# Turning two of twelve softmax tiles by a DMA transpose in 16-bit halves, in a clustered-attention mixer

### What does this kernel compute?

```python
# q, k, v: (2, 8, 768, 64); centroids: (8, 16, 64); all float32
mask = argmax(q_n . c_n)[:, :, :, None] == argmax(k_n . c_n)[:, :, None, :]
scores = np.where(mask, scale * q @ k.T, -1e9)
attn = np.exp(scores - max(scores)); attn /= attn.sum(-1) + 1e-9
x = attn @ v                                   # -> (2, 768, 512)
u = x + token_mlp(x);  x2 = u + channel_mlp(u) # relu inside both
th = x2 @ w_theta
u2 = x2 + tok_r @ (x2 * cos(th)) + tok_i @ (x2 * sin(th))
out = u2 + relu(u2 @ w_ch)
```

### What was edited?

From the second pair on, tiles 3 and 9 of the twelve are not turned on PE. ACT writes their exponentials into `prob_x`; POOL copies the low and high 16-bit halves apart (128x1536 16-bit elements), SP starts one DMA transpose, and POOL joins the halves into all six blocks of `pt`. The six transposes of such a tile on PE and its two evictions (ACT, DVE) are gone. The tile-3 result is used by the second `weighted_v` of the pair, the tile-9 result by the fourth, which runs at the start of the next pair. In POOL's order the tile-3 split stands between the roundings and subtractions of the next q and k; in SP's order the tile-9 transpose stands before the load of the q and k two pairs ahead. `x2_tok`, unused in this stage, lends the buffers. The loads of two weight chunks start after pair 5 and not after pair 0, and weight splits move between pairs; arg-max steps 0 to 2 stand later on DVE, denominators are no longer tied to an eviction, and loops of SP and POOL over the pairs are unrolled.

```diff
+TURNED = (3, 9)
+def turned_tiles(p, s):
+    return len(TURNED) * (p + s // 12 - 1) + sum(x < s % 12 for x in TURNED)
...
+            def turn_tile(p, s):
+                n = turned_tiles(p, s)
+                sp.wait_ge(s_p_halves, n + 1)
+                if n:
+                    sp.wait_ge(s_pt_x, n)
+                sp.dma_start_transpose(p_halves_t, p_halves).then_inc(s_p_halves_t, 16)
...
                     load_v(p, 1)
+                if not first:
+                    turn_tile(p, 3)
                 sp.wait_ge(s_score, 12 * p + 6)
                 stack(p + 1, 0)
                 sp.wait_ge(s_pv, 4 * p + 2)
                 load_v(p + 1, 0)
                 oh_in(p + 1, 0)
+                if not first:
+                    turn_tile(p, 9)
                 if not last:
                     sp.wait_ge(s_sims, p + 3)
                     load_qk(p + 2)
...
+            def split_tile(p, s):
+                n = turned_tiles(p, s)
+                pool.wait_ge(s_exp, 12 * p + s + 1)
+                if n:
+                    pool.wait_ge(s_p_halves_t, 16 * n)
+                pool.tensor_copy(p_halves.rearrange("p (h n) -> p h n", h=2),
+                                 prob_x.bitcast(U16).rearrange("p (n h) -> p h n", h=2)).then_inc(s_p_halves, 1)
+            def join_tile(p, s):
+                half, t = s // HT % 2, s % HT
+                pool.wait_ge(s_p_halves_t, 16 * (turned_tiles(p, s) + 1))
+                pool.wait_ge(s_pv, 4 * p + s // HT - 1)
+                pool.tensor_copy(pt[:, half, :, t * P:(t + 1) * P].bitcast(U16).rearrange("p k (q h) -> p h k q", h=2),
+                                 p_halves_t.rearrange("p (h k) q -> p h k q", h=2)).then_inc(s_pt_x, 1)
...
                 rounded(pair_s[:, 0, 0, :], raw[:, 0, :], [P, S]).then_inc(s_qk_split, 1)
+                if not first:
+                    split_tile(p, 3)
+                pool.wait_ge(s_qk_split, 4 * p + 6)
                 for i in range(2):
                     pool.tensor_tensor(pair_s[:, i, 1, :], raw[:, i, :], pair_s[:, i, 0, :],
                                        ALU.subtract).then_inc(s_qk_split, 1)
...
+                if not first:
+                    join_tile(p, 3)
+                for n in weights:
+                    weights_hi(n)
+                if not first:
+                    split_tile(p, 9)
+                for n in weights:
+                    weights_lo(pool, n)
+                if not first:
+                    join_tile(p, 9)
                 if scaled:
                     scale_q(p + 2)
                     centroids_of(p + 2)
...
                 next_score(p, 5)
-                transposed(p, 0, 3)
-                transposed(p, 1, 3)
+                if first:
+                    transposed(p, 0, 3)
+                    transposed(p, 1, 3)
                 weighted_v(p, 0, 0, first_of_all=first)
```

More of the change, by code:

```diff
@@ L44, with in_first, turned, pe_tiles @@
 HALF_PI = 1.5707963267948966
+TURNED = (3, 9)
+ON_PE = tuple(s for s in range(12) if s not in TURNED)
+def in_first(p, s):
+    return isinstance(p, int) and p == 0 and s < 12
+def turned(p, s):
+    return s % 12 in TURNED and not in_first(p, s)
+def pe_tiles(p, s):
+    if in_first(p, s):
+        return s
+    return len(ON_PE) * (p + s // 12) + len(TURNED) + sum(x < s % 12 for x in ON_PE)
+def turned_tiles(p, s):
+    return len(TURNED) * (p + s // 12 - 1) + sum(x < s % 12 for x in TURNED)
+def prob_slot(p, s):
+    return s % 2 if in_first(p, s) else ON_PE.index(s % 12) % 2
 def clustered_mixer(nc, q, k, v, cent, tok1, tok2, ch1, ch2, theta_w, tok_r, tok_i, ch, out):
@@ L174, in clustered_mixer @@
         s_pt = [sem("s_pt0"), sem("s_pt1")]
+        s_p_halves = sem("s_p_halves")
+        s_p_halves_t = sem("s_p_halves_t")
+        s_pt_x = sem("s_pt_x")
         s_pv = sem("s_pv")
@@ L274, in clustered_mixer @@
         XT_BANK = (2, 3, 4, 5, 6, 7)
+        spare = x2_tok.reshape([P, NT * DM])
+        prob_x = spare[:, 0:S]
+        p_halves = spare[:, S:2 * S].bitcast(U16)
+        p_halves_t = spare[:, 2 * S:3 * S].bitcast(U16).rearrange("p (b q) -> p b q", q=P)
         DEN = [s // HT % 2 * NT + s % HT * 2 + s // NT for s in range(12)]
@@ L336, in _ @@
             pair(0, first=True)
+            for p in range(1, NP - 2):
+                pair(p)
             load_weights(W_CH1[0])
             load_weights(W_CH1[1])
-            with sp.Fori(1, NP - 2) as p:
-                pair(p)
             pair(NP - 2, last=True)
@@ L343, in _ @@
             load_v(NP - 1, 1)
+            turn_tile(NP - 1, 3)
+            turn_tile(NP - 1, 9)
             load_weights(W_CH1[2])
@@ L418, in split_first, with weights_hi, pair @@
                                        ALU.subtract).then_inc(s_qk_split, 1)
[L420 to L423, removed]
+            def split_tile(p, s):
[5 more added lines that the diff above has]
+                                 prob_x.bitcast(U16).rearrange("p (n h) -> p h n", h=2)).then_inc(s_p_halves, 1)
+            def weights_hi(n):
+                hi, _, _, t, w = chunks[n]
+                pool.wait_ge(s_stage[n % 2], 16 * (n // 2 + 1))
+                rounded(hi, stage_ap(n), [P, t, w]).then_inc(w_split[n], 1)
+            def join_tile(p, s):
[4 more added lines that the diff above has]
+                                 p_halves_t.rearrange("p (h k) q -> p h k q", h=2)).then_inc(s_pt_x, 1)
+            def pair(p, first=False, scaled=True, weights=()):
+                if not first:
+                    pool.wait_ge(s_stack[0], 96 * p)
+                pool.wait_ge(s_stack[1], 96 * p + 96)
                 rounded(pair_s[:, 1, 0, :], raw[:, 1, :], [P, S]).then_inc(s_qk_split, 1)
-                pool.wait_ge(s_qk_c, p)
+                pool.wait_ge(s_qk_c, p + 1)
                 rounded(pair_s[:, 0, 0, :], raw[:, 0, :], [P, S]).then_inc(s_qk_split, 1)
-                pool.wait_ge(s_qk_split, 4 * p + 2)
+                if not first:
+                    split_tile(p, 3)
+                pool.wait_ge(s_qk_split, 4 * p + 6)
                 for i in range(2):
@@ L442, in pair @@
                     centroids_of(p + 2)
-                for n in weights[1:2]:
-                    split_weights(n)
             pool.wait_ge(s_k0_lo, 1)
@@ L450, in _, with early @@
             centroids_of(1, first=True)
-            pair(0, first=True, weights=W_TOK2)
-            with pool.Fori(1, NP - 2) as p:
+            pair(0, first=True, weights=W_TOK1)
+            pair(1, weights=W_TOK2)
+            for p in range(2, NP - 2):
                 pair(p)
[L454 to L460, removed]
+            pair(NP - 2, scaled=False, weights=W_CH1[0:1])
+            def early(t):
                 x_tile = x_tok[:, 0:4 * NT, :].rearrange("p (h t) c -> p h t c", h=4)[:, :, t, :]
@@ L465, in _ @@
                 pool.tensor_tensor(lo, x_tile, hi, ALU.subtract).then_inc(s_x_early, 1)
+            pool.wait_ge(s_stack[0], 96 * NP - 96)
+            pool.wait_ge(s_stack[1], 96 * NP)
+            pool.wait_ge(s_sim_pe, NP - 1)
+            pool.wait_ge(s_x, NP)
+            early(0)
+            split_tile(NP - 1, 3)
+            early(1)
+            join_tile(NP - 1, 3)
+            early(2)
+            early(3)
+            split_tile(NP - 1, 9)
+            weights_hi(W_CH1[1])
+            join_tile(NP - 1, 9)
+            weights_lo(pool, W_CH1[1])
             pool.wait_ge(s_x, 2 * NP)
-            split_weights(W_CH1[3])
+            for n in W_CH1[2:4]:
+                split_weights(n)
             pool.wait_ge(s_u_pe, 2 * DT * B)
@@ L569, in transposed @@
             def transposed(p, u, s, first_of_all=False):
-                g = 12 * p + s
-                pe.wait_ge(s_exp, g + 1)
+                pe.wait_ge(s_exp, 12 * p + s + 1)
                 if not first_of_all:
-                    pe.wait_ge(s_pt[u], g)
+                    pe.wait_ge(s_pt[u], pe_tiles(p, s))
                 for i in range(HT):
                     mm = pe.transpose(ps[:, 4 + u, i * P:(i + 1) * P],
-                                      prob[:, s % 2, (HT * u + i) * P:(HT * u + i + 1) * P], ident[:])
+                                      prob[:, prob_slot(p, s), (HT * u + i) * P:(HT * u + i + 1) * P], ident[:])
                 mm.then_inc(s_pt_pe[u], 1)
@@ L583, in weighted_v @@
                 pe.wait_ge(s_v[j], 16 * p + 16)
-                pe.wait_ge(s_pt[0], 3 * n + 3)
-                pe.wait_ge(s_pt[1], 3 * n + 3)
+                after = 3 * (2 * j + half) + 3
+                pe.wait_ge(s_pt[0], pe_tiles(p, after))
+                pe.wait_ge(s_pt[1], pe_tiles(p, after))
+                if turned(p, after - 3):
+                    pe.wait_ge(s_pt_x, turned_tiles(p, after))
                 if j == 0 and half == 0:
@@ L640, in pair @@
                 transposed(p, 1, 2)
-                transposed(p, 0, 2)
                 if not first:
                     o_transpose(p - 1, 1)
+                transposed(p, 0, 2)
```

(61 more changed lines are left out.)

2 lines of the change are left out of this document (removed).

### What did one profiled run look like?

The page is one execution under the profiler, slowest core; times in us unless marked ns, Lnnn a source line. Parts: engine busy times, 40 slices in busy tenths (PEclk is TensorE's granted clock), DMA queues, the critical chain, the costliest instruction groups (busy, mean ns, idle before and its releaser), DMA issues.

```text
span 648.4 us, 10699 instructions
## 1 busy us (share of the span) xinstructions
PE 642.1 (99%) x3914; PEld 571.3 (88%) x3914; DVE 346.9 (54%) x562; ACT 291.4 (45%) x527; POOL 189.7 (29%) x115
## 2 busy tenths in 40 slices
PE   8999999999999999999999999999999999999998
PEld 7767767776777769999999999999999999999997
DVE  5778787787888765343032022222398556651142
ACT  5777777776767754434013013112657245510010
POOL 5673315142247353044021022200374510060000
PEclk8999999999999999999999999999999999999999
DMA  6486654756456411013010010100732120000022
GB/s 222 98 206 179 158 120 124 177 112 158 85 146 130 151 51 50 0 54 110 1 32 17 1 32 16 49 1 0 163 115 16 33 82 0 2 1 1 3 95 97
DMA packets 30798, 50.04 MB, mean 77 GB/s; under 512 B 15824, under 2 KB 19920, under 8 KB 30768
## 3 DMA queue, kind: packets, MB, share of 16 engines
q1 hardware_dynamic: 30768, 49.62, 30.0%
HBM read 24.15 MB, written 3.15 MB: 42 GB/s over the span
## 4 chain that ended last, share of the span: by engine, by line
PE 93%; DVE 4%; ACT 2%; issue 1%; DMA 1%; POOL 0%; POOLq 0%; DVEq 0%
PE ps L521 19%; PE ps L519 19%; PE ps L520 19%; PE ps L576 10%; PE ps L594 10%; PE ps L564 6%; PE ps L565 5%; DVE turn L1410 1%; PE ps L602 1%; PE ps L752 1%; PE ps L540 1%; DMA stage<-tok_r_dram 1%; PE ps L555 1%; PE ps L691 1%; ACT tok_r_s L898 0%
## 5 line engine op out<-in xcount | busy, mean ns | idle before, releaser
L933 ACT ACTIVATE prob<-ps,neg_max 128x768 f32<-128x768 f32 x96 | 86.5, 901 | 35.7 <-DVE neg_max L1234 35.6
L1234 DVE TENSOR_REDUCE neg_max<-ps 128x1 f32<-128x768 f32 x96 | 90.5, 949 | 13.8 <-PE ps L565 12.9
L1056 ACT ACTIVATE g_s<-ps 128x384 fp32r<-128x384 f32 x48 | 23.6, 492 | 139.4 <-PE ps L521 139.4
L521 PE MATMUL ps<-u_s,ch_s 128*128 128x384 f32 (+1 forms) x256 | 85.5, 334 | 0.0
L519 PE MATMUL ps<-u_s,ch_s 128*128 128x384 f32 (+1 forms) x256 | 85.5, 334 | 0.0
L520 PE MATMUL ps<-u_s,ch_s 128*128 128x384 f32 (+1 forms) x256 | 85.5, 334 | 0.0
L576 PE MATMUL ps<-ident,prob 128*128 128x128 f32 x576 | 84.0, 275 | 0.2 <-DVE pt L1244 0.2
L576 PEld LDWEIGHTS ps<-ident,prob 128*128 128x128 f32 x576 | 67.9, 141 | 15.7 <-ACT prob L933 6.0
L564 PE MATMUL ps<-ka,qa 128*128 128x384 f32 x192 | 74.4, 388 | 0.0
L595 PE MATMUL ps<-pt,v_s 128*64 128x384 f32 x192 | 68.8, 494 | 0.0
L594 PE MATMUL ps<-pt,v_s 128*64 128x384 f32 x192 | 68.7, 494 | 0.0
(11 more groups left out here) (162 smaller groups left out, 1327.9 us busy)
## 6 DMA issues: line engine op xcount, KB each, us to landing
stage<-ch_dram SPq DMA_DIRECT2D x9, 768.0 KB, 4.7
qa<-pair_s SPq DMA_DIRECT2D x30, 192.0 KB, 3.0
ka<-pair_s SPq DMA_DIRECT2D x30, 192.0 KB, 4.0
raw<-q_dram SPq DMA_DIRECT2D x8, 384.0 KB, 3.1
raw<-k_dram SPq DMA_DIRECT2D x8, 384.0 KB, 4.5
v_s<-v_dram SPq DMA_DIRECT2D x16, 192.0 KB, 2.4
out_dram<-act_u SPq DMA_DIRECT2D x16, 192.0 KB, 1.9
qb<-pair_s SPq DMA_DIRECT2D x15, 192.0 KB, 3.4
```

Of the source, the lines that this page charges most:

```text
L521: return pe.matmul(o, a_hi, b_hi, start=False, stop=stop)
L933: act.activation(prob[:, s % 2, :].rearrange("p (c k) -> p c k", c=2), ps[:, 2 * (s % 2):2 * (s % 2) + 2, 0:HS], ACT.Exp, bias=neg_max[:, ...
L1234: dve.tensor_reduce(neg_max[:, s % 12:s % 12 + 1], ps[:, slot:slot + 2, 0:HS], AX.XY, ALU.max, negate=True).then_inc(s_max, 1)
```

### What were the times without the change?

| what | value |
|---|---|
| median of 3 runs | 650.64 us (649.74 to 651.31) |
| profiled execution, its time / its span | 650.38 / 648.4 us |
| busy share of the span: PE, DVE, ACT, POOL | 99%, 54%, 45%, 29% |
| granted clock of TensorE | 0.994 mean |
| window 158 to 192 us (inside attention): PE, DVE, ACT, POOL busy | 34.00, 26.89, 25.29, 11.84 us of 34 |
| the same window: DMA share | 0.53 |
| the eight PE products of L540, once a pair, begin in the chain at | 159.74 and 187.71 us |
| POOL, two roundings and two subtractions of a pair | 2.89 and 3.60 us |

### What was predicted before the run?

It took attention to be bound by PE, with hardly a gap over a 27.97 us pair. 650.6 - 10.5 (transposes) + 3.5 (waits) = 643.6 us; it predicted 643.5 us, range 638.5 to 652.0 us.

### Did it help?

Slower: a run takes 1.0% more time than it did.

The changed kernel takes 657.06 us (median of 4 runs, 655.43 to 657.74), the kernel before 650.19 us in the same session. The ratio is 1.010, with a 95% interval of 1.0075 to 1.0125: 6.9 us slower, where 7.1 us faster had been forecast. The profiled execution has a span of 655.6 us.

A forecast was written before the change was run, and what follows sets the result against it.

The forecast's parts named there:

- DVE and ACT each lose two evictions, which keeps their chain from taking the place of PE: In attention, the close-behind chain of score, row maximum, exponential and next score would not become the bound; no time given.
- strongest case for slower: Late tile-3 and tile-9 joins or late raw load stall each pair 2.0 us, 14 us, giving 654.1 us; slower 0.15.
- 1.5 us a pair and 10.5 us over seven pairs: In attention, twelve transposes a pair leave PE, six occupying about 0.75 us between two scores: 10.5 us saved.
- 0.5 us a pair for these waits, 3.5 us in all: Waits on the tight tile-3 chain and on later raw q and k loads and stacking copies cost 3.5 us.
- the pieces: Added work beside PE: a split 1.8 us and join 2.0 us on POOL, a transpose 3.1 to 4.6 us to land.
- The weight chunks moved still have time: The moved weight chunks would still be in time before the channel perceptron; no cost was given.

### Why was the prediction wrong?

**The main cause.** The kernel got slower because a small step on VectorE was moved and was now written from SBUF to SBUF: the denominator step, which adds 1e-9 to the 128x6 row sums of tiles 0 to 2 and 6 to 8 ahead of their reciprocals. In this form it waited for the end of the GpSimd operation that was running. Three of the moved steps fell into weight splits of 2.75 to 3.45 us and took 2.61, 2.61 and 2.31 us in place of 0.15 us, 7.1 us more in all. Row maxima and exponentials stood behind them, and PE waited 2.5, 2.5 and 2.1 us on the exponentials. With the step written by way of PSUM again, one tile's eviction earlier, the kernel took 649.1 us and not 657.1 us. In the kernel before, the moved denominators alone made 651.2 us of 650.4 us; their two long steps (1.14 and 0.90 us) end 0.03 and 0.04 us after a GpSimd operation. The form alone, at places where GpSimd had little left to run, cost almost nothing (649.7 us). The place alone cost nothing: a kernel that wrote the step to PSUM at the changed kernel's places, 0.85 us into the same weight splits, had it done in 0.15 us. So it takes form and place together.

The Trainium skill says this in "SBUF — State Buffer", section "SBUF: two separate sides": VectorE and GpSimd share one port pair as "an exclusive lock, not a bandwidth split". A VectorE operation wants it in a two-port mode, or with two SBUF inputs against a GpSimd operation that reads SBUF; whichever starts first keeps it for the whole instruction, and the other waits. The Trainium skill's page "VectorE: DVE Perf Modes", section "What auto-detection actually checks", adds that a two-port mode needs the single source and the destination in SBUF. With those rules the traces agree: in the attention part of every run, each 128x6 addition from SBUF to SBUF that began with more than 0.2 us of a GpSimd operation still to run ended 0.02 to 0.04 us after it, and each one that wrote PSUM inside such an operation took 0.14 to 0.17 us.

**"DVE and ACT each lose two evictions, which keeps their chain from taking the place of PE."** This is the step that failed first. It counted instructions removed and passed over the ones that were moved. The diff says that the denominators are no longer tied to an eviction; that changed their output from PSUM to SBUF, and GpSimd's new order put the starts of long weight splits beside them. Both were there to read, and the forecast gave them no term and no rival. VectorE lost 7.3 us of evictions and gained 7.1 us of such waits. Its strongest case for slower (654.1 us, from late joins and a late raw load) named the wrong cause: with the denominators put right, leaving out all of the added work gained 0.9 us.

**"1.5 us a pair and 10.5 us over seven pairs."** This term was wrong as well, by some 8 us. PE looked gapless, so every transpose was taken to be on the path. With the denominators written by way of PSUM and all the added GpSimd and DMA work left out, the kernel took 648.2 us, a gain of 2.2 us; in the best order found, with the added work left out, 647.2 us, a gain of 3 us. The two tiles differ. With the denominators so written and only tile 3 turned the kernel took 648.3 us, with only tile 9 turned 653.5 us, with both 649.1 us: tile 3 is worth 4.4 us beside tile 9, and tile 9 nothing beside tile 3 (0.8 us at most in the best order, inside the spread of the runs). A pair of the fastest kernel, which has both turned and takes 647.4 us, shows where its 1.5 us went. The place of tile 3's transposes gave 0.65 us and the two places of tile 9's together 0.44 us, 1.09 us in all. Of this, 0.53 us was lost elsewhere in the pair: 0.19 us around transposes of the attention output that the change had moved on PE (put back, they saved it and lost 0.13 us in the next stretch), 0.27 us between the next pair's first score and the fourth product with v, and 0.07 us ahead of the second. What is left is 0.56 us a pair. A busy engine was in part filling time that the chains of other engines need anyway.

**"0.5 us a pair for these waits, 3.5 us in all."** Too high, with the pieces sized about right. A split took 1.46 us (forecast 1.8), a join 1.93 us (2.0), a transpose 3.8 us to land (3.1 to 4.6). Leaving all of it out gained 0.9 us in one order and 0.3 us in the best one, in both with overlapping intervals. In the changed kernel's steady pairs PE waited on a centroid copy for 0.8 us once and on a join for 0.2 us once.

The three terms make up the 13.5 us by which the forecast missed: 8.0 us of denominators and 8.3 us of transposes that were not gained (10.5 less 2.2), less 2.6 us of waits that did not come (3.5 less 0.9), 13.7 us in all.

**"The weight chunks moved still have time."** Right for PE, which reached the channel perceptron without a new wait on them. But on GpSimd their splits now stood beside the denominators, and the three long steps waited for them.

**What stays open.** With the denominators one eviction earlier still, at that of tile 7, the kernel takes 647.4 us, and some 7.5 us of the 10.5 us forecast are missing. The stretches of a pair say where, but only in part why. Part may be the new order and not the turned tiles: with only tile 3 turned, the pair lost 0.31 us in two stretches in which PE did the same work as before, 2.2 us over seven pairs. With only tile 9 turned the kernel was 3.1 us slower than the kernel before, with less work on PE. No kernel had the new order and turned neither tile, which would have priced the order by itself; the arg-max steps that stand later on VectorE are among what it holds. Nor was it tested what makes the stretch from the next pair's first score to the fourth product with v longer (4.68 to 4.95 us). The variants of the changed kernel that tried other orders of maxima, exponentials, arg-max steps and head sums lost 1.4 to 9.0 us against the kernel they began from. A shorter way for the mask rows was not tried.

### What carries over to other kernels?

Before taking work off a busy engine, ask of each piece what the stretch around it waits for: two tiles of the same size were worth 4.4 us and, in the same order, nothing. When a small VectorE step moves, look at where its operands lie and at what GpSimd does at that moment; here an output in PSUM kept it at 0.15 us. And read a diff's moved lines with the same care as its removed ones.

### What did the runs show that was not expected?

A swap of two adjacent VectorE instructions (head sum ahead of eviction 8) made the kernel before 11.5 us slower (661.7 us), 1.5 us a pair: from 90 to 226 us the head sums waited 14.9 us on ACT's copies, against 5.6 us without the swap, and the eviction stood behind them.

The same wait on GpSimd shows in operations with two SBUF inputs: the DVE and POOL timelines of the changed kernel behind attention have

```profile
261.28 2.61 DVE L1364 TENSOR_TENSOR x_s<-x_tok,x_s 128x512 fp32r<-128x512 f32 x1
264.27 3.53 DVE L1364 TENSOR_TENSOR x_s<-x_tok,x_s 128x512 fp32r<-128x512 f32 x1
268.19 0.68 DVE L1364 TENSOR_TENSOR x_s<-x_tok,x_s 128x512 fp32r<-128x512 f32 x1
```

```profile
260.58 2.75 POOL L435 TENSOR_TENSOR ch_s<-stage,one 128x1536 fp32r<-128x1536 f32 x1
263.41 3.84 POOL L299 TENSOR_TENSOR ch_s<-stage,ch_s 128x1536 fp32r<-128x1536 f32 x1
```

The first two end 0.56 and 0.55 us after POOL's operations (263.33 and 267.25 us), so they ran once those were over; the third, with POOL idle, takes 0.68 us. PE waited only 0.5 us for them.
